# Channel-half storage of the filtered spectrum, and the first tile's inverse transform and norm spread over six chunks

**Profiler page.** The page is one execution under the profiler, slowest core; times in us unless marked ns, Lnnn a source line. Parts: engine busy times, 40 slices in busy tenths (PEclk is TensorE's granted clock), DMA queues, the critical chain, the costliest instruction groups (busy, mean ns, idle before and its releaser), DMA issues.

```text
span 1261.2 us, 20467 instructions
## 1 busy us (share of the span) xinstructions
PE 1244.6 (99%) x7268; PEld 1214.6 (96%) x7268; DVE 683.6 (54%) x1162; ACT 552.3 (44%) x1108; POOL 163.0 (13%) x165
## 2 busy tenths in 40 slices
PE   8979999999999999999999999999999999999998
PEld 5658999999999999999999999999999999999998
DVE  5674454544545445554454375555555555555555
ACT  3444333333333333333344364555454545554554
POOL 7653111011110111101120030000000000000000
PEclk9988999999999999999999999999999999999999
DMA  9855000000000000000010000000000000000000
GB/s 273 246 180 179 14 13 14 1 13 12 13 12 0 12 12 12 12 1 12 0 67 1 2 1 14 13 14 12 12 12 12 12 12 12 12 12 12 13 6 20
DMA packets 16999, 41.07 MB, mean 33 GB/s; under 512 B 1856, under 2 KB 12224, under 8 KB 16320
## 3 DMA queue, kind: packets, MB, share of 16 engines
q1 hardware_dynamic: 16960, 40.55, 10.2%
HBM read 28.10 MB, written 12.45 MB: 32 GB/s over the span
## 4 chain that ended last, share of the span: by engine, by line
PE 96%; DMA 2%; POOL 1%; issue 1%; SPq 0%; DVE 0%; ACT 0%; POOLq 0%; ACTq 0%
PE bank L375 30%; PE bank L376 30%; PE bank L377 30%; PE bank L360 2%; PE bank L328 1%; PE bank L349 1%; DMA by_j<-w_b 1%; PE bank L339 1%; DMA x_ring<-x 1%; POOL spec L905 0%; DMA z_ring<-by_j 0%; PE bank L372 0%; PE bank L371 0%; SPq L242 0%; POOL val_lo L910 0%
## 5 line engine op out<-in xcount | busy, mean ns | idle before, releaser
L773 DVE TENSOR_TENSOR h<-bank,act 128x376 f32<-128x376 f32 x192 | 104.6, 545 | 307.3 <-PE bank L377 298.1
L819 DVE SCALAR_TENSOR_TENSOR h<-act,consts 128x376 f32<-128x376 f32 x256 | 159.7, 624 | 189.4 <-ACT act L637 185.4
L550 ACT ACTIVATE act<-bank 128x376 f32<-128x376 f32 x192 | 93.1, 485 | 369.5 <-PE bank L377 369.3
L637 ACT ACTIVATE act<-bank 128x376 f32<-128x376 f32 x256 | 124.1, 485 | 223.6 <-PE bank L377 223.5
L376 PE MATMUL bank<-h_lo,out_hi 128*128 128x376 f32 x512 | 171.3, 335 | 0.0
L377 PE MATMUL bank<-h_hi,out_lo 128*128 128x376 f32 x512 | 171.3, 335 | 0.0
L375 PE MATMUL bank<-xn_hi,in_hi 128*128 128x376 f32 x512 | 171.1, 334 | 0.2 <-issue 0.2
L375 PE MATMUL bank<-h_hi,out_hi 128*128 128x376 f32 x512 | 171.2, 334 | 0.0
L376 PE MATMUL bank<-xn_lo,in_hi 128*128 128x376 f32 x512 | 171.0, 334 | 0.0
L377 PE MATMUL bank<-xn_hi,in_lo 128*128 128x376 f32 x512 | 170.3, 333 | 0.0
L825 DVE SCALAR_TENSOR_TENSOR h_lo<-h,consts,h_hi 128x376 fp32r<-128x376 f32 x256 | 157.8, 616 | 0.2 <-ACT h_hi L646 0.2
(11 more groups left out here) (81 smaller groups left out, 2048.2 us busy)
## 6 DMA issues: line engine op xcount, KB each, us to landing
x_ring<-x SPq DMA_DIRECT2D x16, 384.0 KB, 9.5
f<-filt SPq DMA_DIRECT2D x8, 768.0 KB, 12.2
by_j<-w_b SPq DMA_DIRECT2D x4, 1536.0 KB, 8.8
z_ring<-by_j SPq DMA_DIRECT2D x32, 192.0 KB, 2.9
out<-staged SPq DMA_DIRECT2D x32, 188.0 KB, 1.9
in_raw<-w_in SPq DMA_DIRECT2D x1, 2048.0 KB, 7.6
out_raw<-w_out SPq DMA_DIRECT2D x1, 2048.0 KB, 7.6
gate_raw<-w_gate SPq DMA_DIRECT2D x1, 1536.0 KB, 9.7
```

Source lines behind the costliest of these rows:

```text
L550: nc.scalar.activation(act[:, c % 2], bank[2 * (c % 2)][:, 0:TILE], ACT.Silu).then_inc(silu_done, 1)
L637: nc.scalar.activation(act[:, c % 2], bank[c % 4][:, 0:TILE], ACT.Relu).then_inc(relu_done, 1)
L773: nc.vector.tensor_tensor(h[:, c % 2], bank[2 * (c % 2) + 1][:, 0:TILE], act[:, c % 2], ALU.mult).then_inc(hmul_done, 1)
L819: nc.vector.scalar_tensor_tensor(out=h[:, c % 2], in0=act[:, c % 2], scalar=sc2, in1=act[:, c % 2], op0=ALU.mult, op1=ALU.mult).then_inc(q ...
```

**Timings so far.**

- time, median of 3: 1262.51 us (1260.37 to 1262.64)
- the profiled execution's own time: 1262.98 us
- its span: 1261.2 us
- TensorE (PE) busy: 1244.6 us, 99%
- VectorE (DVE) busy: 683.6 us, 54%
- ScalarE (ACT) busy: 552.3 us, 44%
- GpSimd (POOL) busy: 163.0 us, 13%
- mean DMA rate: 33 GB/s over the span

**Computes.**

```python
def attn(x, filt_r, filt_i):                  # x (2, 3008, 256), filt (1505, 256)
    X = np.fft.rfft(x, axis=1)
    Y = X * (filt_r + 1j * filt_i)[None]
    return np.fft.irfft(Y, n=3008, axis=1)    # float32

def moe(x, w_gate, w_val, w_out, rms_g):      # x (6016, 256), w_gate, w_val (256, 1536), w_out (1536, 256)
    rms = np.sqrt(np.mean(x * x, axis=-1, keepdims=True) + 1e-06)
    xn = x / rms * rms_g
    g = xn @ w_gate
    return (g / (1.0 + np.exp(-g)) * (xn @ w_val)) @ w_out

def moe2(x, w_in, w_out, s, b):               # w_in (256, 2048), w_out (2048, 256)
    r = np.maximum(x @ w_in, 0.0)
    return (s * (r * r) + b) @ w_out

out = moe2(moe(attn(x, filt).reshape(6016, 256), ...), ...)
```

**Change tried.**

- A chunk now holds 32 neighbouring channels, so the first four chunks of a batch element fill channel half 0 and the last four fill half 1. The buffer of step 3 and its copy in DRAM are laid out by half. Each half is stored when its four chunks are done, each partition as one contiguous run, and is loaded back by half, with its own semaphore.
- A tile of step 4 takes 94 columns in each of its four matmuls instead of 96, and is copied out as one plain row of 376.
- Step 4 of tile 0 moves to q = 10 (half 0) and q = 12 (half 1), step 4 of tile 1 to q = 14 and after. The sums stay at q = 13, ahead of the second part of step 3. The copies of these tiles' results go from VectorE to ScalarE. The square root reads the sums from PSUM with scale and bias, so that VectorE's separate scaling (L747) goes in every tile; reciprocal and scaling of tile 0 move to the end of q = 13 on VectorE.
- The gate weights are loaded in two parts and their pieces are split in another order; the last splits of gate and value weights, and step 3 of the last chunk, move into tile 0 of the gated layer. The first two casts of the down weights move ahead of it.
- Which tokens stand in a tile changes, and with it the order in which the host lays out inputs and outputs.

```diff
@@ -38,14 +38,15 @@
 COLS = PAIRS * HALVES * NJ
 XRING = 3
 XROWS = 96
-BM = 96
-R4 = 4
+BM = 2 * NM
+GROUPS, PACK = 4, 8
 TB1, TB2, TB3, TB4 = 96, 120, 376, 504
 
 PIECE1 = 384
 BLOCKS1 = FF1 // PIECE1
 PIECES1 = 4 * BLOCKS1
 PIECES1D = 2 * BLOCKS1
+ORDER1 = ((0, 0), (0, 1), (1, 0), (0, 2), (1, 1), (0, 3), (1, 2), (1, 3))
 PIECE2O = 512
 PIECE2 = HALVES * FF2 // TILES
 
...
@@ -110,8 +111,8 @@
             [OFF_Y + (3 + 6 * n) * KB for n in range(3)] + [OFF_Y + 24 * KB + (3 + 6 * n) * KB for n in range(3)]
             + [OFF_IN2 + (24 + 6 * n) * KB for n in range(2)])]
         tabs = at("tabs", [P, TB4], F32, OFF_Y + 21 * KB)
-        w_fft = [at("w_b0", [P, NJ, DIM], F32, OFF_W1 + 24 * KB), at("w_b1", [P, NJ, DIM], F32, OFF_IN2)]
-        z_ring = at("z_ring", [XROWS, 2, R4, DIM], F32, OFF_O2 + 8 * KB)
+        w_fft = [at("w_b0", [P, HALVES, NJ, P], F32, OFF_W1 + 24 * KB), at("w_b1", [P, HALVES, NJ, P], F32, OFF_IN2)]
+        z_ring = at("z_ring", [XROWS, 2, HALVES, GROUPS, P], F32, OFF_O2 + 8 * KB)
         warm = at("warm", [P, 512], F32, OFF_O2 + 4 * KB)
 
         W = 12 * KB
...
@@ -193,7 +194,7 @@
 
         def piece1(i):
 
-            n, block, k = i // (2 * BLOCKS1), i // HALVES % BLOCKS1, i % HALVES
+            (n, block), k = ORDER1[i // HALVES], i % HALVES
             cols = slice(block * PIECE1, (block + 1) * PIECE1)
             return [w[:, k, cols] for w in ((gate_raw, gate_hi, gate_lo), (val_raw, val_hi, val_lo))[n]]
 
...
@@ -244,50 +245,61 @@
             def load_f(n):
                 sp.dma_start(f_tiles[n][:].rearrange("p k c -> p (k c)"), filt[n]).then_inc(f_in[n], 16)
 
-            def store_w(b, n):
-                part = slice(n * NJ // 2, (n + 1) * NJ // 2)
-                sp.dma_start(by_j[b, part].rearrange("j p d -> p j d"), w_fft[b][:, part]).then_inc(w_stored[b], 16)
-
-            def load_z(b, r0, par):
-                for rp in range(2):
-                    sp.dma_start(z_ring[rp * 48:(rp + 1) * 48, par],
-                                 by_j[b].rearrange("j (c r) d -> (j c) r d", c=2)[:, bass.ds(r0 + rp * R4, R4)]
-                                 ).then_inc(z_in[par], 16)
+            def store_w(b, half):
+
+                sp.wait_ge(w_done, CHUNKS * (2 * b + half + 1))
+                sp.dma_start(by_j[b, half].rearrange("p j d -> p (j d)"),
+                             w_fft[b][:, half].rearrange("p j d -> p (j d)")).then_inc(w_stored[b][half], 16)
+
+            def load_z(b, half, row0, par):
+                sp.dma_start(z_ring[:, par, half],
+                             by_j[b, half].rearrange("p j d -> (p j) d")[bass.ds(row0, GROUPS * XROWS)]
+                             .rearrange("(s p) d -> p s d", p=XROWS)).then_inc(z_in[par][half], 16)
+
+            def load_gate(part):
+                cols = slice(part * FF1 // 2, (part + 1) * FF1 // 2)
+                sp.dma_start(gate_raw[:, :, cols], w_gate.rearrange("p (h f) -> p h f", h=HALVES)[:, :, cols]).then_inc(gate_in[part], 16)
 
             load_x(0)
             sp.dma_start(tabs[:, 0:TB2], tab[:, 0:TB2]).then_inc(tab1_in, 16)
             load_x(1)
             load_f(0)
             sp.dma_start(tabs[:, TB2:], tab[:, TB2:]).then_inc(tab2_in, 16)
+            load_x(2)
             load_f(1)
-            for q in range(2, 8):
+            load_f(2)
+            for q in range(3, 8):
                 load_x(q)
                 load_f(q)
             load_x(8)
             load_x(9)
+            store_w(0, 0)
+            load_x(10)
             sp.dma_start(consts[:], small).then_inc(consts_in, 16)
-            sp.dma_start(gate_raw[:].rearrange("p h f -> p (h f)"), w_gate).then_inc(gate_in, 16)
-            load_x(10)
             load_x(11)
-            sp.wait_ge(w_done, 2 * CHUNKS)
-            store_w(0, 0)
+            sp.wait_ge(w_stored[0][0], 16)
+            for t in range(2):
+                load_z(0, 0, t * GROUPS * XROWS, t)
+            load_gate(0)
+            store_w(0, 1)
             load_x(12)
-            store_w(0, 1)
             load_x(13)
-            sp.wait_ge(w_stored[0], 32)
-            load_z(0, 0, 0)
-            load_z(0, 8, 1)
+            sp.wait_ge(w_stored[0][1], 16)
+            for t in range(2):
+                load_z(0, 1, t * GROUPS * XROWS, t)
             load_x(14)
             sp.dma_start(val_raw[:].rearrange("p h f -> p (h f)"), w_val).then_inc(val_in, 16)
             load_x(15)
+            load_gate(1)
             sp.dma_start(down_raw[:], w_out).then_inc(w1d_in, 16)
             for t in range(2, 4):
                 sp.wait_ge(s4_mm, 2 * t - 2)
-                load_z(0, 8 * t, t % 2)
-            sp.wait_ge(w_done, 4 * CHUNKS)
-            for n in range(2):
-                store_w(1, n)
-            sp.wait_ge(w_stored[1], 32)
+                for half in range(HALVES):
+                    load_z(0, half, t * GROUPS * XROWS, t % 2)
+            for half in range(HALVES):
+                store_w(1, half)
+            for half in range(HALVES):
+                sp.wait_ge(w_stored[1][half], 16)
             sp.wait_ge(p_done, 6 * ALL)
             sp.dma_start(in2_raw[:], w_in2).then_inc(in2_in, 16)
...
@@ -295,7 +307,8 @@
                 with sp.Fori(4 if b == 0 else first, first + TILES // 2 - 1, 2) as i:
                     for par in range(2):
                         sp.wait_ge(s4_mm, 2 * (i + par) - 2)
-                        load_z(b, (i + par - first) * 8, par)
+                        for half in range(HALVES):
+                            load_z(b, half, (i + par - first) * GROUPS * XROWS, par)
 
             sp.wait_ge(s4_mm, 2 * TILES)
...
@@ -351,21 +364,21 @@
 
             def step4(t, par, half):
                 if is0(t, 1):
-                    pe.wait_ge(z_in[par], 32)
+                    pe.wait_ge(z_in[par][half], 16)
                 else:
-                    pe.wait_ge(z_in[par], 16 * (t - par) + 32)
+                    pe.wait_ge(z_in[par][half], 8 * (t - par) + 16)
                 if not is0(t) or half:
                     pe.wait_ge(y_done, 2 * t + half)
-                for k in range(R4):
-                    mm = nc.tensor.matmul(bank[7][:, k * BM:(k + 1) * BM], z_ring[:, par, k, half * P:(half + 1) * P],
-                                          s4m, start=True, stop=True)
+                for k in range(GROUPS):
+                    mm = nc.tensor.matmul(bank[7][:, k * BM:(k + 1) * BM], z_ring[:, par, half, k], s4m,
+                                          start=True, stop=True)
                 mm.then_inc(s4_mm, 1)
 
             def sums(t):
                 b = 7 if is0(t) else 6
                 pe.wait_ge(ssl_done, t + 1)
                 if not is0(t):
-                    pe.wait_ge(var_done, t)
+                    pe.wait_ge(sqrt_done, t)
                     if is0(t, 1):
                         pe.wait_ge(w_done, 2 * ALL)
...
@@ -382,7 +395,7 @@
                 if c == 0:
                     pe.wait_ge(xl_done, t + 1)
                 if is0(t) and c % 3 == 0:
-                    pe.wait_ge(w1_lo, PIECES1 // 2 + 2 * (c // 3 + 1))
+                    pe.wait_ge(w1_lo, min(6 + 4 * (c // 3), PIECES1))
                 if not (isinstance(q, int) and q < 2):
                     pe.wait_ge(hmul_done, q - 1)
...
@@ -425,26 +438,27 @@
             step3(1, 1)
             for q in range(3, ALL - 1):
                 step2(q)
-                if q == 12:
+                if q == 10:
                     pe.wait_ge(consts_in, 16)
                     step4(0, 0, 0)
+                if q == 12:
+                    step4(0, 0, 1)
+                if q == 14:
+                    pe.wait_ge(sqrt_done, 1)
+                    step4(1, 1, 0)
                 step3(q - 1, 0)
                 step1(q + 1, 0)
                 step1(q + 1, 1)
-                step3(q - 1, 1)
-                if q == 12:
-                    step4(0, 0, 1)
                 if q == 13:
                     sums(0)
+                step3(q - 1, 1)
             step2(ALL - 1)
-            pe.wait_ge(var_done, 1)
-            step4(1, 1, 0)
+            step4(1, 1, 1)
+            gate_val(0, 0, 0)
             step3(ALL - 2, 0)
-            gate_val(0, 0, 0)
+            pe.wait_ge(p_done, 6 * (ALL - 1))
+            gate_val(0, 0, 1)
             step3(ALL - 2, 1)
-            step4(1, 1, 1)
-            gate_val(0, 0, 1)
-            step3(ALL - 1, 0)
 
 
...
@@ -472,8 +486,10 @@
                     else:
                         hidden(0, 0, c + LAG1 - C1)
                     if is0(t) and c == 0:
+                        step3(ALL - 1, 0)
+                    down(t, par, c)
+                    if is0(t) and c == 0:
                         step3(ALL - 1, 1)
-                    down(t, par, c)
                     if c == 3 and not last:
...
@@ -523,15 +539,22 @@
             def w_out_copy(q, dp):
                 b, n = q // CHUNKS, q % CHUNKS
                 a.wait_ge(s3_mm, 2 * q + dp + 1)
```

(183 more changed lines are left out.)

4 lines of the change are left out of this document (2 added, 2 removed).

**Forecast.** TensorE was taken to bound the kernel; 9.0 us of waits plus about 3.5 us of clock, minus 1 us for new short waits, gave 11.5 us: predicted 1251.0 us, range 1247.0 to 1258.0 us.

**Outcome.** About level: a run takes 0.31% less time than it did.

| | before | after |
|---|---|---|
| median, runs | 1262.43 us, 8 | 1258.20 us, 8 |
| range | 1259.84 to 1265.24 | 1255.71 to 1262.11 |
| ratio | | 0.9969, 95% interval 0.9956 to 0.9983 |
| the profiled execution's own time | 1262.98 us | 1262.11 us |
| its span | 1261.2 us | 1260.3 us |

The kernel became 4 us faster, 0.3%; 11.5 us had been forecast. The median lies 0.2 us outside the range of the forecast. The execution profiled first was the slowest of the eight. The same kernel was run in three more jobs (medians 1256.58, 1258.26 and 1256.80 us); over all its 25 executions the median is 1257.06 us. One of the further profiles, of an execution of 1256.67 us, stands beside the first where it matters.

What follows compares the result with a forecast made beforehand.

Steps and rivals of the forecast that it cites:

- What bounds the time: From 125 to 465 us TensorE is busy 340.00 of 340.00 us at full clock; VectorE work dropped there buys nothing.
- two columns less in each matmul of step 4: In step 4, two columns in 96 fewer were to add a few tenths to the gain.
- the three waits ahead of it: TensorE's waits of 1.5 us (returning spectrum), 2.0 us (spectrum sum), 2.9 us (value weight's low half), forecast to shrink to little.
- 2 us of slow clock: Over 90 to 100 us the clock averages 0.66, costing some 2 us of matmul time, to be won back.
- the down wait of 2.6 us: TensorE's 2.6 us wait for the low half of a down weight, forecast to shrink to little.
- 1.5 us of slow clock: A shorter slow-clock stretch after the down wait, costing perhaps 1.5 us, to be won back.
- minus 1 us for new short waits in tile 0: In tile 0, new short waits were to take 1 us off the gain.
- four waits of 9.0 us: From last chunks into tile 0, TensorE waits for returning spectrum, spectrum sum, value and down weights; all to shrink to little.
- the way to end slower: Tile 0: fourth gate product waits for GpSimd's squares and split pieces, clock falls, return load late: 1266 us; slower 0.04.
- The clock term: Slow clock over 90 to 100 us and after the down wait: about 3.5 us to be won back.
- The returned spectrum: TensorE's 1.5 us wait goes: half 0 is in DRAM early, half 1 needs one store instead of two.
- The change starts this chain a chunk earlier: Reciprocal and scaling run behind chunk 13's products, not ahead of chunk 14's on VectorE, so products and GpSimd's splits come sooner.

**Why the gain was some 5 us and not 11.**

**What bounds the time: right.** Behind tile 0 nothing moved: 1119.8 us of the span before and 1120.0 to 1120.1 us after, though an instruction of 0.55 us went from VectorE in each of those tiles. The few tenths forecast for two columns less in each matmul of step 4 did not show either. In the rows of chunks 10 to 15 a half of step 4 takes 1.03 to 1.13 us before and 1.13 us after. The change acts in the passage from chunk 9 to the first activation of tile 1 only. There the two profiles before took 91.6 and 90.2 us and four of the changed kernel 84.3 to 85.5 us.

**The first part of the passage came as forecast, the second did not.** Tile 0 has twelve gate products on TensorE, each followed by its value product and by an activation (silu) on ScalarE. From chunk 9 to the third gate product of tile 0 it took 51.9 and 50.4 us before and 42.0 us in all four profiles of the changed kernel: 8.4 to 9.9 us less, where the three waits ahead of it (6.4 us) and 2 us of slow clock had been forecast. A pair of step 3 matmuls, 0.7 us or less, moved out of this part. From the third gate product to the first silu of tile 1 it took 39.7 us before and 42.3 to 43.5 us after: 2.5 to 3.8 us more, where some 3 us less had been forecast (the down wait of 2.6 us and 1.5 us of slow clock, minus 1 us for new waits).

**The term that failed: "minus 1 us for new short waits in tile 0".** The forecast let four waits of 9.0 us in all shrink to nearly nothing and put 1 us for new ones. In the changed kernel TensorE still waits in this stretch 2.7 us for the low half of a value weight, 1.7 us for the low half of a down weight (2.6 us before) and 0.6 us for the square sum: 5.0 us, so that the waits gave 4.0 us and not 8.0. The main cause of the small gain is a queue on GpSimd. It does 5.0 us of work for tile 1's norm (99.09 to 104.10 us), which is wanted late, ahead of the low halves of two pieces of the value weights, which the fourth gate product wants at once. The wait before the first gate product was not removed, it was moved three products on. With these two pieces put ahead of the squares, and nothing else, the kernel took 1252.0 us, 4.6 us faster than the changed kernel beside it, and from the third gate product to tile 1 it took 37.3 us in place of 42.3; with the low half of the first down weight piece also put ahead of the first low half of the gated product on VectorE, 1251.2 us, where 1251.0 had been forecast. I had named this very mechanism as the way to end slower, and gave it too little weight in the sum.

**The clock term: right in kind, and part of it paid again.** Forecast were 3.5 us won back. At the first gate products it was won: these matmuls start 0.17 us apart where they were 0.31. But behind the new gap the clock falls again, in all four profiles of the changed kernel: from the third gate product to the first silu of tile 1 they took 43.5, 42.3, 42.3 and 43.5 us, and three kernels with the same wait and the clock at 1.00 took 40.7 to 40.8 us (old order of loads, step 4 of tile 0 back at chunk 12, scaling back on VectorE). That costs 1.5 to 2.8 us in such an execution. It does not explain the whole miss: five of the 25 executions of the changed kernel have a mean clock of 1.000, and they took 1254.9 to 1255.7 us. The forecast also left out a third place at half clock before: in one of the two profiles step 1 behind the wait for the returned spectrum took 3.41 us where it takes 1.92, clock 0.57 over 70 to 74 us.

**The returned spectrum: right.** The 1.5 us went, and it is the storage that removed it: storage alone gives 1260.9 us (ratio 0.9990, 0.9979 to 1.0000), with the three other waits unchanged.

**"The change starts this chain a chunk earlier": wrong in the reason.** Step 4 of tile 0 moved back to chunk 12 changed nothing that shows (1257.1 us; the reciprocal 0.2 us later). The reciprocal does start sooner, 28.3 us after chunk 9 where it was 33.0 and 31.5 us in the two profiles of before, and yet it stays between the products of chunks 13 and 14. Of the 33.0 us, 1.5 us are the half clock just named. The rest goes down in steps: 31.5 us before, 29.9 us with the storage alone, which takes the wait for the spectrum away; 28.9 us in the changed kernel with the scaling of the sum back on VectorE; 28.3 us without it. The 1.0 us between storage and the rest of the schedule was not measured apart. A candidate is the low half of tile 0's square sum, 0.90 us on VectorE ahead of chunk 13's second products before and now GpSimd's; the list of changes leaves this move out. The sums on TensorE also stand ahead of a pair of step 3 matmuls now and not behind it.

Why the waits of 2.0 us for the spectrum sum and 2.9 us ahead of the first gate product went is less certain. Putting TensorE's old order back around the first gate product changed nothing that shows (1255.8 us against 1256.8 beside it). In the kernel before, value pieces done early took away the 2.9 us and gave 2.2 us, and left 2.8 us for the spectrum sum. The storage alone brought the chain 1.6 us forward and left both waits as they were. What remains is two things that act together: six split pieces instead of ten for the first gate product, and less work on VectorE in front of chunk 14's products. That is concluded from what the other parts do not do. The chain's instructions were not shortened alone, nor were the copies of tile 1's results, which went from VectorE to ScalarE, put back alone.

**The start.** Up to chunk 9 profiles of one kernel differ by 4 us (50.5 to 54.8 us for the changed one). A loss of up to a microsecond by the new order of loads may hide in that; putting the old order of loads back did not change the best kernel (1251.1 against 1251.2 us).

**What to carry to other kernels.**

When a wait is to be removed by asking for fewer pieces ahead of a stage, follow the pieces that are left to the product that wants them next, and look at what stands before them in their engine's queue: work is to be queued by when it is wanted, not by the tile it belongs to. Count the new waits from rows (five microseconds of GpSimd work in front of a piece wanted within three products is no "short wait"), since a moved gap can cost its clock again as well. And take a second profile before believing a difference of a few microseconds: the first one here was the slowest execution of eight.

**What the runs showed of the hardware.**

**The same gap does not always cost clock.** TensorE's instructions and the wait of 2.75 us are the same in these two executions; the first is the changed kernel in its second profile (100 to 110 us: clock 0.83), the second the changed kernel with the scaling of the sum as an instruction of its own on VectorE (clock 1.00). TensorE's timelines behind the wait:

```profile
101.87 0.44 PE L388 MATMUL bank<-xn_hi,gate_hi 128*128 128x376 f32 x1 [2.75 <-POOL val_lo L921]
...
103.28 0.52 PE L389 MATMUL bank<-xn_lo,val_hi 128*128 128x376 f32 x1
...
106.61 0.34 PE L388 MATMUL bank<-xn_hi,gate_hi 128*128 128x376 f32 x1
```

```profile
102.32 0.44 PE L388 MATMUL bank<-xn_hi,gate_hi 128*128 128x376 f32 x1 [2.75 <-POOL val_lo L927]
...
103.63 0.34 PE L389 MATMUL bank<-xn_lo,val_hi 128*128 128x376 f32 x1
...
105.54 0.34 PE L388 MATMUL bank<-xn_hi,gate_hi 128*128 128x376 f32 x1
```

In the first the clock falls to 1.2 GHz 1.1 us after work has begun again and stays there for some 3.5 us; in the second it does not fall. One kernel alone differs as well: in the first profile of the changed kernel 18 matmuls behind this gap take over 0.5 us in the row, from the start of work on, in the second profile 10. The changed kernel's times go with its mean granted clock, 1255.71 us at 1.000 and 1260.95 and 1262.11 us at 0.995, though the start has a part in that. The Trainium skill, "TensorE: Matmul & The Clock Gate", section "What's actually happening", says that the clock is gated by a monitor of recent activity that runs freely against the kernel, so that the same kernel shows different numbers of slow matmuls. The trace agrees in that, with 18 and 10 in two profiles of one kernel; what in an execution decides it, no run here shows.

**VectorE slows beside GpSimd when both its inputs are in SBUF.** The same subtraction for a down piece took 0.55 us in one place and 1.79 us in another; that of the first `h_lo` (the low half of the gated product) 1.08 us beside 0.54 us later on. Products that read PSUM and SBUF stayed at 0.55 us beside the same GpSimd work. From the timelines of VectorE and GpSimd, of the second profile of the changed kernel and of the kernel with value pieces and down piece put ahead and the old order of loads:

```profile
94.90 1.74 POOL L931 TENSOR_TENSOR sq<-y 128x752 f32<-128x752 f32 x1
95.27 1.79 DVE L775 TENSOR_TENSOR down_lo<-down_raw,down_hi 128x384 fp32r<-128x384 f32 x1
96.98 0.54 DVE L801 TENSOR_TENSOR h<-bank,act 128x376 f32<-128x376 f32 x1
```

```profile
92.08 0.55 DVE L773 TENSOR_TENSOR down_lo<-down_raw,down_hi 128x384 fp32r<-128x384 f32 x1
92.16 2.31 POOL L919 TENSOR_TENSOR gate_lo<-gate_raw,gate_hi 128x384 fp32r<-128x384 f32 x2
93.48 1.41 DVE L807 TENSOR_TENSOR h_lo<-h,h_hi 128x376 fp32r<-128x376 f32 x1 [0.85 <-ACT h_hi L580]
94.44 2.66 POOL L919 TENSOR_TENSOR val_lo<-val_raw,val_hi 128x384 fp32r<-128x384 f32 x2
96.17 1.35 DVE L773 TENSOR_TENSOR down_lo<-down_raw,down_hi 128x384 fp32r<-128x384 f32 x1
```

In the second excerpt the down piece's subtraction that ran at 0.55 us had started just before GpSimd's next piece (92.16 us), and the one behind it took 1.41 us. By their ends the long subtractions are held up, and not stretched throughout: each of the three beside a GpSimd row ends 0.42 us behind the end of that row, however long it took (97.06 behind 96.64, 94.89 behind 94.47, 97.52 behind 97.10 us). So up to 1.2 us of the down wait of 1.7 us is the surplus of one subtraction that ran beside GpSimd's squares, three times as long as it needs, and the `h_lo` ahead of it in VectorE's queue had lost 0.5 us in the same way. The Trainium skill, "SBUF — State Buffer", section "SBUF: two separate sides", says that the two engines share a port pair, which one instruction holds for its whole length while the other engine is blocked, and that VectorE needs it for an instruction with two SBUF inputs when GpSimd reads SBUF. The trace agrees: the instructions with one input in PSUM stayed at 0.54 and 0.55 us, and the three long ones ended 0.42 us behind GpSimd's. That the whole surplus is the wait for this port was not tried by an edit of its own.
